# Weight loads moved in the sync queue, a distance table built in parts, and a ratio kept in PSUM

**Trace summary.** How to read it: one execution, slowest core, us unless ns; L and a number is a source line. 1 busy time by engine, 2 the same in 40 slices (tenths; PEclk the granted TensorE clock), 3 DMA queues, 4 the chain that set the end, 5 groups by cost and what they waited for, 6 DMA issues and landing times.

```text
span 671.9 us, 9562 instructions
## 1 busy us (share of the span) xinstructions
PE 637.6 (95%) x3048; PEld 506.4 (75%) x3048; DVE 500.8 (75%) x763; ACT 321.0 (48%) x664; POOL 316.6 (47%) x225
## 2 busy tenths in 40 slices
PE   3986999999999999999999998999999999999986
PEld 2665777777877777778888886888878887778864
DVE  6673766666376666645455569999989999899994
ACT  5671333333143323222111175777777777777772
POOL 5989200000000000001444486888878888788882
PEclk9997999999999999999999998999999999999998
DMA  6774121111000111010323210000010000100001
GB/s 202 200 232 126 32 52 28 28 45 40 0 27 27 46 36 28 9 48 16 102 95 114 98 32 0 1 1 0 1 63 0 0 0 0 62 1 0 1 0 65
DMA packets 38931, 31.26 MB, mean 47 GB/s; under 512 B 9008, under 2 KB 33264, under 8 KB 38896
## 3 DMA queue, kind: packets, MB, share of 16 engines
q1 hardware_dynamic: 38896, 30.83, 15.2%
HBM read 27.67 MB, written 3.15 MB: 46 GB/s over the span
## 4 chain that ended last, share of the span: by engine, by line
PE 76%; POOL 9%; ACT 5%; issue 3%; DMA 3%; SPq 2%; DVE 1%; POOLq 0%; ACTq 0%; DVEq 0%
PE ps_h L583 26%; PE ps_y L606 19%; PE ps_y L608 13%; PE ps_s L535 4%; POOL denom L1257 4%; POOL numer L1259 4%; PE ps_s L583 3%; PE ps_o L556 3%; PE ps_o L583 2%; DMA kT<-in_k 2%; PE ps_o L545 2%; ACT denom L760 2%; PE ps_y L502 2%; ACT h_sq L753 1%; SPq L377 1%
## 5 line engine op out<-in xcount | busy, mean ns | idle before, releaser
L1042 DVE RECIPROCAL denom<-denom 128x512 f32<-128x512 f32 x48 | 160.4, 3341 | 10.2 <-POOL denom L1257 10.2
L1250 POOL TENSOR_TENSOR win_lo<-stage,win_hi 128x1024 fp32r<-128x1024 f32 x8 | 19.2, 2402 | 265.4 <-DVE win_hi L1019 265.4
L583 PE MATMUL ps_h<-xy_hi,win_hi 128*128 (+1 forms) x288 | 119.2, 414 | 0.7 <-DVE xy_lo L961 0.7
L583 PE MATMUL ps_h<-xy_lo,win_hi 128*128 (+1 forms) x288 | 113.1, 393 | 0.0
L583 PE MATMUL ps_h<-xy_hi,win_lo 128*128 (+1 forms) x288 | 112.9, 392 | 0.0
L1257 POOL TENSOR_TENSOR denom<-denom,q_abs 128x512 f32<-128x512 f32 x48 | 79.0, 1646 | 39.5 <-ACT denom L760 39.5
L740 ACT ACTIVATE g_hi<-g 128x512 fp32r<-128x512 f32 x48 | 30.3, 631 | 138.3 <-PE ps_y L606 128.6
L608 PE MATMUL ps_y<-wout_hi,g_hi 128*128 128x512 f32 x192 | 77.7, 405 | 8.8 <-DVE g_lo L1054 8.8
L1036 DVE TENSOR_TENSOR g_lo<-g,g_hi 128x512 fp32r<-128x512 f32 x48 | 33.5, 697 | 65.9 <-ACT g_hi L740 65.9
L1259 POOL TENSOR_TENSOR numer<-numer,h_sq 128x512 f32<-128x512 f32 x48 | 80.3, 1672 | 3.7 <-ACT numer L764 3.7
L606 PE MATMUL ps_y<-g_hi,wout_hi 128*128 128x512 f32 x192 | 80.8, 421 | 0.0
(11 more groups left out here) (138 smaller groups left out, 1170.5 us busy)
## 6 DMA issues: line engine op xcount, KB each, us to landing
stage<-in_w_in SPq DMA_DIRECT2D x8, 512.0 KB, 3.4
stage<-in_w_out SPq DMA_DIRECT2D x8, 512.0 KB, 3.3
qT<-in_q SPq DMA_DIRECT2D x48, 64.0 KB, 2.4
kT<-in_k SPq DMA_DIRECT2D x24, 128.0 KB, 2.3
vv<-in_v SPq DMA_DIRECT2D x24, 128.0 KB, 2.2
out<-xy_raw SPq DMA_DIRECT2D x12, 256.0 KB, 2.2
xy_raw<-in_w_in SPq DMA_DIRECT2D x4, 512.0 KB, 5.7
xy_raw<-in_w_out SPq DMA_DIRECT2D x4, 512.0 KB, 5.6
```

The lines of the kernel that those rows point to most:

```text
L583: mm = pe.matmul(ps_h_at(layer, m), w[:, kc, cut], x[:, blk, kc, :], start=(kc == 0 and n == 0), stop=(kc == KC - 1 and n == 2))
L1042: dve.reciprocal(denom[:, r, :], denom[:, r, :]).then_inc(inverse_ready, 1)
```

**Timings so far.**

| what | us |
|---|---|
| median of three runs | 672.76 |
| the profiled execution | 673.6 |
| its span | 671.9 |
| TensorE busy | 637.6 |
| VectorE busy | 500.8 |
| GpSimd busy | 316.6 |
| ScalarE busy | 321.0 |
| mean granted TensorE clock, of full | 0.988 |
| granted clock, 60 to 70 us | 0.74 |
| granted clock, 405 to 420 us | 0.89 |
| TensorE busy, 385 to 600 us (VectorE) | 209.6 (203.4) |

**Task.**

```python
# attention: batch 2, heads 8, seq 768, head_dim 64; n_global 8, n_local 96
scores = scale * q @ k.T - slopes * dist          # -1e9 where neither local nor global
a = exp(scores - max(scores)); a = a / (sum(a) + 1e-9)
x = (a @ v)                                       # as 1536 tokens x 512
# layer 1: w_in 512 x 2048, w_out 2048 x 512
h = x @ w_in
x = (max(h, 0) + alpha * min(h, 0)) @ w_out
# layer 2: other weights of the same shapes
h = x @ w_in
top = a[0] + a[1]*h + a[2]*h**2 + a[3]*h**3
under = 1 + abs(b[0])*abs(h) + abs(b[1])*h**2 + 1e-6
out = (top / under) @ w_out
```

**Modification.** Five things are changed.

- SyncE: of layer 1's weight pieces only the first is issued early; the others follow one at a time behind the q, k and v loads of later steps, two at a time in block 1. The loop over blocks 1 and 2 is written out.
- The distance table's second part is made in two pieces in later steps, and ScalarE makes its biases in a matching order.
- The reciprocal of layer 2 is written into the PSUM bank that held h; the ratio is made in place there; the rounded g and its rest are read from there. The bank is given back when the rest of g is made. ScalarE waits for the ratio, not for the rest of g, before it overwrites the numerator.
- `output` runs its eight products with the rounded g first, over all four banks, and then the four with the rest of g, for which alone it waits.
- In the last `output` the signal for the first two banks comes two matmuls before the end.

```diff
             def load_qk(ab, i, batch, t):
                 s = STEPS * ab + i
-                slot, early = (i // PAIRS) % 2, in_block0(ab) and i < PAIRS
+                slot, early = (i // PAIRS) % 2, s < PAIRS
                 two, loaded = slice(i % PAIRS, i % PAIRS + 2), (i % PAIRS) // 2
-                tile = slice(t * P, (t + 1) * P) if isinstance(t, int) else bass.ds(t * P, P)
+                tile = slice(t * P, (t + 1) * P)
                 if not early:
                     sp.wait_ge(scored, s - 2)
                 for h in range(2):
...
             load_qk(0, 2, 0, 0)
             load_piece(order1, 0, 0)
             load_v(0, 0, 0, 0)
-            load_piece(order1, 0, 1)
             load_v(0, 2, 0, 0)
             sp.dma_start(alpha_sb[:, :], alpha).then_inc(consts_in, 16)
             load_ab(ab_sb[:, 0:6], consts_in)
-            for i in range(2, 4):
-                load_piece(order1, 0, i)
-            def due(i):
-
-                return len(stage1) + (i - 2) * WHOLE // STEPS
-
-
-            for i in range(PAIRS, STEPS, 2):
-                load_qk(0, i, 0, i // PAIRS)
-                for piece in range(due(i - 2), due(i)):
-                    load_piece(order1, 0, piece)
-                if i > PAIRS:
-                    load_v(0, i - 2, 0, (i - 2) // PAIRS)
-            load_v(0, STEPS - 2, 0, BT - 1)
-            for piece in range(due(STEPS - 2), 2 * PIECES):
-                load_piece(order1, 0, piece)
-            with sp.Fori(0, BLOCKS - 1) as blk:
-                def tile_at(i):
-
-                    (b0, t0), (b1, t1) = (divmod(BT * r + i // PAIRS, TPB) for r in (1, 2))
-                    return blk * (b1 - b0) + b0, blk * (t1 - t0) + t0
-
-                load_qk(blk + 1, 0, *tile_at(0))
-                for i in range(2, STEPS, 2):
-                    load_qk(blk + 1, i, *tile_at(i))
-                    load_v(blk + 1, i - 2, *tile_at(i - 2))
-                load_v(blk + 1, STEPS - 2, *tile_at(STEPS - 2))
+            piece = 1
+            for at_block in range(BLOCKS):
+                for i in range(0 if at_block else PAIRS, STEPS + 2, 2):
+                    if i < STEPS:
+                        load_qk(at_block, i, *divmod(BT * at_block + i // PAIRS, TPB))
+                    if i > (0 if at_block else PAIRS):
+                        load_v(at_block, i - 2, *divmod(BT * at_block + (i - 2) // PAIRS, TPB))
+                    if i < STEPS:
+                        for _ in range(2 if at_block else 1):
+                            if piece < 2 * PIECES:
+                                load_piece(order1, 0, piece)
+                                piece += 1
             sp.wait_ge(x_ready, STEPS * BLOCKS)
             sp.wait_ge(g_ready, MC * (BLOCKS - 1))
             for n in range(2 * PIECES):
...
                     c2 = MC * blk + m
                     if layer == 1 and not (isinstance(c2, int) and c2 < 4):
-                        pe.wait_ge(h_read, c2 - 3)
+                        pe.wait_ge(g2_ready, c2 - 3)
                     elif layer == 1 and c2 >= 2:
                         pass
                     elif not (isinstance(c, int) and c < 2):
...
             def output(layer, blk, m, half, order, wait_w, after):
                 c = MC * (blk + BLOCKS * layer) + m
-                if half == 0 and layer == 1:
-                    pe.wait_ge(g2_ready, MC * blk + (m + 1))
-                elif half == 0:
-                    pe.wait_ge(g_ready, c + 1)
                 if half == 0:
+                    if layer == 1:
+                        pe.wait_ge(g2_hi_ready, MC * blk + (m + 1))
+                    else:
+                        pe.wait_ge(g_hi_ready, c + 1)
                     if wait_w:
                         pe.wait_ge(w_ready, 2 * PIECES * layer + consumed_piece(order, m))
-                for j in range(2 * half, 2 * half + 2):
-                    if m == 0:
+                passes = [(j, w, g_hi) for j in range(KC) for w in (wout_hi, wout_lo)] + [(j, wout_hi, g_lo) for j in range(KC)]
+                for n in range(half * len(passes) // 2, (half + 1) * len(passes) // 2):
+                    j, w, g = passes[n]
+                    if m == 0 and n in (0, 2, 4, 6):
                         pe.wait_ge(y_read, (blk + BLOCKS * layer) * KC + (j + 1))
-                    for n, (w, g) in enumerate(((wout_hi, g_hi), (wout_hi, g_lo), (wout_lo, g_hi))):
-                        flags = dict(start=(m == 0 and n == 0), stop=(m == MC - 1 and n == 2))
-                        cut = slice(j * P, (j + 1) * P)
-                        if layer == 0:
-                            mm = pe.matmul(ps_y[:, j, :], w[:, m, cut], g[:, m % 2, :], **flags)
-                        else:
-                            mm = pe.matmul(ps_y[:, j, :], g[:, m % 2, cut], w[:, m, :], **flags)
+                    if n == 2 * KC and layer == 1:
+                        pe.wait_ge(g2_ready, MC * blk + (m + 1))
+                    elif n == 2 * KC:
+                        pe.wait_ge(g_ready, c + 1)
+                    flags = dict(start=(m == 0 and n < 2 * KC and n % 2 == 0), stop=(m == MC - 1 and n >= 2 * KC))
+                    cut = slice(j * P, (j + 1) * P)
+                    if layer == 0:
+                        mm = pe.matmul(ps_y[:, j, :], w[:, m, cut], g[:, m % 2, :], **flags)
+                    else:
+                        mm = pe.matmul(ps_y[:, j, :], g[:, m % 2, cut], w[:, m, :], **flags)
+                    if after is None and m == MC - 1 and n == 2 * KC + 1:
+                        mm.then_inc(y_half_done, 1)
                 if half == 1:
                     mm.then_inc(y_done, 1)
-                elif after is None and m == MC - 1:
-                    mm.then_inc(y_half_done, 1)
             def run_block(layer, blk, attention, after, wait_w, wait_next):
                 for what, arg in block_events(layer, attention, after):
...
                     act.wait_ge(denom_ready, u)
                 act.activation(q_abs[:, :], ph, ACT.Abs, scale=ab_sb[:, 6:7]).then_inc(abs_ready, 1)
                 if not (isinstance(u, int) and u < 2):
-                    act.wait_ge(ratio_ready, u - 1)
+                    act.wait_ge(inverse_ready, u - 1)
                 act.wait_ge(square_ready, u + 1)
                 act.activation(denom[:, r, :], h_sq[:, :], ACT.Identity, scale=ab_sb[:, 7:8],
                                bias=ab_sb[:, 8:9]).then_inc(denom_square, 1)
                 if not (isinstance(u, int) and u < 2):
-                    act.wait_ge(g2_ready, u - 1)
+                    act.wait_ge(ratio_ready, u - 1)
                 act.activation(numer[:, r, :], ph, ACT.Identity, scale=ab_sb[:, 3:4],
                                bias=ab_sb[:, 2:3]).then_inc(line_ready, 1)
                 if not (isinstance(u, int) and u == 0):
...
             def split2(blk, m):
                 act.wait_ge(ratio_ready, MC * blk + (m + 1))
                 act.wait_ge(y_done, MC * blk + (m + MC * BLOCKS - 1))
-                act.activation(g_hi[:, m % 2, :], numer[:, m % 2, :], ACT.Copy).then_inc(g2_hi_ready, 1)
+                act.activation(g_hi[:, m % 2, :], ps_h_at(1, m), ACT.Copy).then_inc(g2_hi_ready, 1)
             def end1(blk):
                 act.wait_ge(y_done, blk * MC + MC)
...
             steps = dict(exp=exps, turn_prob=turn_prob, attend=attend)
             first_steps = dict(exp=first_exps, turn_prob=first_turn_prob, attend=first_attend)
             act.wait_ge(dist_ready, 1)
-            for head in range(HEADS):
+            for head in range(4):
                 first_bias(head, slice(3 * P, 4 * P), D_FIRST)
             for what, arg in prologue_events():
                 if what in first_steps:
                     first_steps[what](arg)
-                if what == "exp" and 1 <= arg <= PAIRS:
+                if what == "exp" and arg < 2:
+                    for head in (2 * arg + 4, 2 * arg + 5):
+                        first_bias(head, slice(3 * P, 4 * P), D_FIRST)
+                elif what == "exp" and arg < 2 + PAIRS:
                     act.wait_ge(dist_ready, 3)
-                    for head in (2 * arg - 2, 2 * arg - 1):
+                    for head in (2 * arg - 4, 2 * arg - 3):
                         first_bias(head, slice(0, 3 * P), D_ODD)
             def before(blk, m):
...
                 dve.tensor_tensor(dist[:, D_FIRST:D_FIRST + P], glob_charge, glob_fill, ALU.add).then_inc(dist_ready, 1)
                 dve.wait_ge(dist_ready, 1)
-            def later_distances():
+            def later_keep():
                 before, cut = slice(P, 2 * P), slice(P, P + GLOB)
                 chained(dve.scalar_tensor_tensor(out=keep[:, before], in0=rel[:, before], scalar=nn[:, 1:2], in1=keep[:, before],
                                                  op0=ALU.is_lt, op1=ALU.mult))
                 chained(dve.tensor_tensor(charge[:, before], rel[:, before], keep[:, before], ALU.mult))
```

(20 more changed lines are left out.)

**Outcome.** The kernel now needs 2.7% less time.

The changed kernel took 655.08 us (653.07 to 655.87, four runs) against 672.83 us before on the same chip: 17.75 us less, a ratio of 0.9732 with a 95% interval of 0.971 to 0.9754. The profiled execution took 655.03 us and its span is 653.3 us, 18.6 us under that of before (671.9).

The account below looks back on a forecast made before the run. The prediction took TensorE to bound the kernel, busy 637.6 of 671.9 us. From 672.8 us it took 11 us for prologue and block 1 and 10 for layer 2, and added 0.4: 652 us, range 645 to 661.

Parts of the forecast that it names:

- step 4's q and k would land 3.4 us sooner: Prologue: with one weight piece ahead instead of four, step 4's loads land in about 2.4 us, not 5.83; 3.4 us gained.
- A later wait of the same kind: Prologue: a later wait for loads, like that of step 4, should lose about 1 us.
- The wait for block 1's q and k: Start of block 1: the 4.5 us wait for the q and k loads should vanish.
- the slow clock behind it: Block 1, 60 to 70 us: TensorE's clock of 0.74 should vanish with the load wait, worth about 2 us.
- Eight matmuls with the rounded g: Layer 2 outputs: eight matmuls cover 1.8 us of each wait for g_lo; 6 of 8.8 us expected back.
- The ratio out of SBUF: Layer 2 gate: ratio 1.78 to about 0.7 us, period 5.51 to under TensorE's 5.44; 2 us over the last two blocks.
- A slow clock in layer 2: Layer 2: the first output's slow clock after the gap and a like stretch near the end give 2 us.
- The PSUM banks held longer: Layer 2: holding the banks costs nothing, since the output before already wanted that g_lo.
- the later signal: Last output of layer 2: the later signal costs 0.4 us.
- The way to the other side: Layer 2: VectorE's work per slice passes 5.9 us, losing 0.5 us in each of 48 slices: 676 us; chance of slower 0.03.

**Why the prediction was right, and where its terms were off.**

The change made the kernel 17.8 us faster (655.08 against 672.83 us), and two causes share it. The load order brings about 8 us ahead of layer 2: with the old order alone put back, ScalarE's square of slice 1 of layer 2 ran at 392.14 us instead of 384.36 (392.52 before) and the kernel took 662.88 us. The faster gate and the new output order together bring 10.6 us in layer 2 (273.6 to 263.0 us, from ScalarE's square of slice 1 to the last matmul): with the ratio back in SBUF layer 2 took 270.4 us, with the old output order 269.4 us. I had forecast 652 us (645 to 661), 11 us ahead of layer 2 and 10 us in it. The two mechanisms held; several sizes came right only as errors in them cancelled. Below, the lead is by how much earlier than in the kernel before a step's first matmul, its score, starts.

- **With fewer weight pieces ahead of them, step 4's q and k would land 3.4 us sooner.** The size came right by luck: the lead at step 4 is 3.2 us, and at step 15 it still is. The load gave more, about 5 us: it was issued 2.2 us earlier (9.69 against 11.87 us), which I had left out, and no k load issued in the first 20 us took over 2.9 us, so by estimate it was there by 12.6 us, against 17.70. VectorE took about 2 us of that away: step 4's score waited until 14.50 us as TensorE stood 2.0 us waiting for step 1's probabilities, behind a piece of the distance table that took 2.36 us beside GpSimd's work on the weights (0.30 before). With four weight pieces early again and the rest unchanged, the load came at 17.78 us and step 4 with it, and step 16 fell back from 53.06 to 55.88.
- **A later wait of the same kind would become 1 us shorter.** Wrong: step 12's load took 4.82 us to land instead of 4.01, and TensorE's wait for it is 1.2 us where it was 0.7, so that 1 us wasn't there to be had. The lead, 4.1 us at step 6 and 3.7 us at step 11, is 3.3 us at step 12 and stays about so to step 15.
- **The wait for block 1's q and k would vanish, and the slow clock behind it.** Right: the lead grows from 3.2 to 7.9 us at step 16 and to 10.0 us at step 17, that is 4.6 us for the wait and 2.1 us for the stretch that had a granted clock of 0.74.
- **Left out: VectorE in the first steps of block 1.** The lead shrinks from 10.0 us at step 17 to 8.3 us at step 20. TensorE waits there twice for probabilities, 0.9 us at 61 and 0.5 us at 74 us. VectorE's two operations that make them took 1.08 and 1.68 us together, each time beside an operation of GpSimd on the weights, and 0.62 us at 65 us without one. With the pieces moved back GpSimd is busy with layer 1's weights beyond 80 us, where before it was done by 71.6. This 1.7 us and the 1 us above are why 8 us came where I had 11.
- **Eight matmuls with the rounded g would give 6 of the 8.8 us of waits back.** Right in size: of the five waits for the rest of g 2.1 us are left. But it isn't the output order's own: it holds only with the faster gate. With the order alone (ratio in SBUF) the waits are 4.3 us for the rest of g and 2.3 us for the rounded g; with the faster gate alone they are 7.9 us.
- **The ratio out of SBUF would bring 2 us.** The mechanism was right and the size wrong. VectorE's ratio fell from 1.77 to 0.68 us, and GpSimd's sum and product from about 1.7 to 1.3 us. Both had two inputs in SBUF before; now one input of the ratio is in PSUM. Before, the ratio ended 0.55 us after GpSimd's sum, about what it needs alone, and GpSimd's next product 1.15 us after the ratio. The Trainium skill says in "SBUF — State Buffer", section "SBUF: two separate sides", that a VectorE operation with two SBUF inputs and a GpSimd operation that reads SBUF take one pair of ports as an exclusive lock for the whole operation, whichever starts first. The traces agree with it by these two figures. The gate's period before was 5.51 us, with VectorE idle for none of it; after it is 5.44 us, TensorE's own, with 0.9 us idle. I priced 0.07 us a slice over two blocks. Taking the ratio back costs 7.4 us. TensorE's waits for the gate, 6.6 us instead of 2.1, then stand at the block starts, where the gate falls behind as ScalarE copies four output banks, and at the end; that the slack on VectorE decides how fast the gate makes this up is argued from where they stand.
- **Left out: the numerator's wait.** I gave the whole gain of the ratio to its duration. With the ratio in PSUM, but the numerator's tile kept until the rest of g is made, as before, the ratio took 0.68 us and yet the period was 5.52 us, layer 2 took 269.6 us and the kernel 662.87. Without the earlier release of that tile the shorter ratio is worth nothing that is clear of noise: layer 2 took 0.8 us less than with the ratio in SBUF (270.4 us), and the kernels were 11.8 and 11.5 us under their kernels before. The reciprocal may not overwrite the PSUM bank before ScalarE has read it, so ScalarE's two lines (1.45 us) stand between the rest of g and the next reciprocal. The gain needs all three: the ratio out of SBUF, the numerator's tile free at the ratio, and the output order; with any one of them back layer 2 took 269.4 to 270.4 us.
- **A slow clock in layer 2 would give 2 us back.** Partly: the first gap is shorter (1.9 us instead of 3.1) but is still followed by twelve matmuls in 4.12 us instead of 2.72. The slow stretch near the end is gone. In the kernel with the old load order the same 1.9 us gap was followed by no slow clock and layer 2 took 261.4 us, so 1.6 us of this term came out differently with nothing changed in layer 2.
- **The PSUM banks held longer would cost nothing, and the later signal 0.4 us.** Right, with half the price: TensorE has no wait for a bank that its rows show; from last matmul to end it is 6.0 us against 5.8.
- **The way to the other side: with its output in PSUM VectorE's work per slice would pass 5.9 us.** It didn't: the reciprocal took 3.36 us, and VectorE works 4.5 us of each slice's 5.44. Its price doesn't add up as I wrote it: 0.5 us in each of 48 slices is 24 us, and 652 + 24 = 676 us is the time with the prologue's gain whole, not in part.

The parts are not additive. In layer 2 each alone brings 3.2 us (order) and 4.2 us (ratio), both 10.6. The split of the distance table had no place in my sum and shows none: undone alone the kernel took 653.75 us, 20.1 us under its kernel before. Whether it costs a little on the whole stays open; one of its pieces is what held step 4 back above.

**What to carry to other kernels.**

Where one queue issues all loads, a load that must wait for a buffer holds up all that stand behind it: put loads that wait for a slow consumer behind those that the next step needs, one per step. Then look at what the consumer's later work runs into: here it made VectorE's operations of the next steps longer. When an engine of a pipeline is shortened, follow the ring through the buffers before counting the gain: here 1.1 us less in one operation brought at most 0.8 us until a wait in another engine was moved from the last reader of a tile to an earlier one. And where a product is split into rounded parts and rests, run what needs only the rounded parts first; its worth depends on whether the producer is faster than the consumer on average.

**What the runs showed of the hardware that I had not expected.**

- VectorE's reciprocal of 128x512 f32 costs the same with its output in PSUM: 3.36 against 3.34 us. The rest of g takes 0.67 us read from PSUM and 0.62 us from SBUF.
- The same wait is not always followed by a slow clock. In the changed kernel and in the one with the old loads TensorE waits 1.9 us for the same g_lo. TensorE in this stretch of either (window; busy us and matmuls; granted clock; DMA share; GB/s), the changed kernel first:

```profile
395.00:420.00 25.00, 23.09 (x95) 0.93 0.00 1
```

```profile
395.00:420.00 25.00, 23.10 (x102) 1.00 0.00 0
```

With the same busy time one ran 95 matmuls and the other 102; that is the 1.6 us between 263.0 and 261.4 us of layer 2. Two more kernels with that 1.9 us wait differ in the same way: granted 0.93 with the distance table in one part (95 matmuls), 1.00 with four weight pieces early (102). What decides it, no run here shows.
- VectorE's place beside GpSimd moves the prologue by 2 us. Four kernels with the same instructions up to layer 1 had step 4's score at 13.26, 14.50, 15.16 and 15.48 us, and TensorE's wait for step 1's probabilities was 0.8, 2.0, 2.5 and 3.0 us: that is nearly the whole spread. In each, one or two pieces of the distance table took 1.1 to 2.4 us instead of 0.3 to 0.4, while GpSimd worked on the first weight piece. Three of the four, with the same layer 1 too, had the square of slice 1 at 381.93, 384.36 and 385.00. The kernel before spread by 0.3 us beside the changed kernel and by up to 3.6 us beside the others.
